# Attention's tiles begun every second place in place of every third

### What does this kernel compute?

```python
# q, k, v: (8, 8, 576, 64)
k_p = k.reshape(B, H, Sp, pool, D).mean(axis=3)
v_p = v.reshape(B, H, Sp, pool, D).mean(axis=3)
scores = scale * np.matmul(q, k_p.transpose(0, 1, 3, 2))
scores = scores - np.max(scores, axis=-1, keepdims=True)
attn = np.exp(scores)
attn = attn / (np.sum(attn, axis=-1, keepdims=True) + 1e-09)
x = np.matmul(attn, v_p)          # -> (4608, 512)
h = x @ w_in;  x = (h * (1.0 / (1.0 + np.exp(-h)))) @ w_out      # 512 -> 2048 -> 512
h = x @ w_in2; x = (h * np.clip(h + 3.0, 0.0, 6.0) / 6.0) @ w_out2
```

### What was edited?

From batch 3 on tile c of a batch begins at `base + 2 * c - 3` in place of `base + 3 * c - 3`. The transposed keys stay at `base - 4` and the first tile at `base - 3`; the second begins at base - 1 (before: base), the last at base + 5 (before: base + 9), and its values come at base + 10 (before: base + 14).

```diff
     if b == 2:
         return U, [U + 2 * c + 1 for c in range(CT)], (1, 2, 4, 5)
     base = U * (b - 1)
-    return base - 4, [base + 3 * c - 3 for c in range(CT)], (1, 2, 4, 5)
+    return base - 4, [base + 2 * c - 3 for c in range(CT)], (1, 2, 4, 5)
```

### What does the profiler show before the change?

One profiled execution on the slowest core, in us unless ns is written; L12 is line 12 of the kernel. 1 busy time (PEld: TensorE's weight loads), 2 busy tenths in 40 slices (PEclk: granted clock), 3 DMA queues, 4 the chain that ended last, 5 costly groups with the idle time before them and its releaser, 6 DMA issues.

```text
span 1645.4 us, 33472 instructions
## 1 busy us (share of the span) xinstructions
PE 1621.3 (99%) x13970; PEld 1591.3 (97%) x13970; DVE 1304.6 (79%) x1981; ACT 739.7 (45%) x956; POOL 378.1 (23%) x495
## 2 busy tenths in 40 slices
PE   8899999999999999999999999999999999999998
PEld 7799999999999999999999999999999999999998
DVE  6886776677677998888888877776778998988896
ACT  4454444344334655555555434444443534433342
POOL 4866644442004400000003611111115200000000
PEclk8899999999999999999999999999999999999999
DMA  8455555555345533333335433333336434444431
GB/s 208 143 154 171 184 167 153 179 178 157 113 158 178 181 129 129 128 129 129 128 129 180 154 129 129 128 129 129 129 141 218 162 123 132 134 136 136 138 131 65
DMA packets 140311, 240.58 MB, mean 146 GB/s; under 512 B 49537, under 2 KB 75137, under 8 KB 140161
## 3 DMA queue, kind: packets, MB, share of 16 engines
q1 hardware_dynamic: 90416, 222.33, 39.8%
q10 hardware_dynamic: 49744, 16.13, 3.9%
HBM read 134.61 MB, written 103.81 MB: 145 GB/s over the span
## 4 chain that ended last, share of the span: by engine, by line
PE 84%; DVE 9%; POOL 3%; DMA 2%; issue 1%; ACT 1%; SPq 0%; DVEq 0%; ACTq 0%
PE zw L765 4%; PE acc L687 4%; PE zw L766 4%; PE zw L767 4%; PE acc L765 4%; PE acc L689 4%; PE acc L767 4%; PE acc L766 4%; PE acc L688 4%; PE xy L687 4%; PE zw L687 4%; PE zw L688 4%; PE zw L689 4%; PE att L687 3%; PE att L689 3%; PE att L688 3%
## 5 line engine op out<-in xcount | busy, mean ns | idle before, releaser
L1096 ACT ACTIVATE g_hi<-g_raw 128x1792 fp32r<-128x1792 f32 x142 | 240.7, 1695 | 144.7 <-DVE g_raw L1366 144.6
L1376 DVE TENSOR_TENSOR g_lo<-g_raw,g_hi 128x1792 fp32r<-128x1792 f32 x142 | 287.8, 2028 | 0.0
L589 POOL TENSOR_TENSOR w_raw<-w_raw 128x256 f32<-128x256 f32 x32 | 37.0, 1156 | 508.0 <-DMA w_raw<-in_moe_w_in_dram 327.2
L1088 ACT ACTIVATE g_raw<-g_raw 128x1024 f32<-128x1024 f32 x71 | 75.1, 1058 | 107.9 <-DMA g_raw<-hidden 107.3
L1342 DVE SCALAR_TENSOR_TENSOR h_buf<-h_relu,h_buf 128x1024 f32<-128x1024 f32 x56 | 73.4, 1310 | 51.2 <-ACT h_relu L1117 49.9
L617 POOL TENSOR_TENSOR kv_stage<-kv_stage 72x256 f32<-72x256 f32 x104 | 81.7, 786 | 131.0 <-DMA kv_stage<-in_v_dram 75.8
L1117 ACT ACTIVATE h_relu<-h_buf,half 128x1024 f32<-128x1024 f32 x56 | 64.5, 1152 | 83.7 <-DVE h_buf L1334 83.6
L1360 DVE TENSOR_TENSOR g_raw<-g_raw 128x256 f32<-128x256 f32 x142 | 62.1, 437 | 49.6 <-ACT g_raw L1088 34.1
L1334 DVE TENSOR_TENSOR h_buf<-zw,u 128x512 f32<-128x512 f32 x72 | 49.5, 688 | 58.4 <-PE zw L689 58.3
L687 PE MATMUL xy<-xr_hi,w_hi 128*128 128x256 f32 x288 | 92.4, 321 | 1.9 <-DVE h_buf L1334 1.8
L687 PE MATMUL att<-xr_hi,w_hi 128*128 128x256 f32 x288 | 82.2, 285 | 4.1 <-DVE w_lo L1466 2.3
(11 more groups left out here) (254 smaller groups left out, 6535.6 us busy)
## 6 DMA issues: line engine op xcount, KB each, us to landing
hidden<-h_buf SPq DMA_DIRECT2D x144, 512.0 KB, 3.0
g_raw<-hidden SPq DMA_DIRECT2D x142, 512.0 KB, 3.3
first_layer_t<-y_out SPq DMA_DIRECT2D x18, 512.0 KB, 4.5
x_raw<-first_layer_t SPq DMA_DIRECT2D x9, 1024.0 KB, 6.2
out_dram<-y_out SPq DMA_DIRECT2D x18, 512.0 KB, 4.1
w_raw<-in_moe_w_in_dram SPq DMA_DIRECT2D x16, 512.0 KB, 6.3
w_raw<-in_moe_w_out_dram SPq DMA_DIRECT2D x16, 512.0 KB, 5.3
kv_stage<-in_v_dram SPq DMA_DIRECT2D x56, 144.0 KB
```

Source lines behind the costliest of these rows:

```text
L1088: nc.scalar.activation(h, h, ACT.Silu).then_inc(g_active, 1)
L1096: nc.scalar.activation(g_hi[slot(n)][:], raw_at(n)[:], ACT.Copy).then_inc(g_rounded, 1)
L1376: nc.vector.tensor_tensor(g_lo[slot(n)][:], raw_at(n)[:], g_hi[slot(n)][:].bitcast(fp32), ALU.subtract)\
```

### What were the times without the change?

| | before |
|---|---|
| time, median of 3 runs | 1644.42 us (1643.4 to 1645.86) |
| the profiled execution: its time | 1647.21 us |
| its span | 1645.4 us |
| TensorE (PE) busy | 1621.3 us, 99% |
| VectorE (DVE) busy | 1304.6 us, 79% |
| ScalarE (ACT) busy | 739.7 us, 45% |
| GpSimd (POOL) busy | 378.1 us, 23% |
| granted TensorE clock, mean | 0.993 |

### What was expected?

The prediction took TensorE to bound the kernel where the change acts. It summed -0.2 us of restarts and about 0.5 us of edge waits to +0.3 us, so 1644.7 us, unchanged (chance 0.83), range 1641.5 to 1648.5 us.

### Did it help?

| | before | after |
|---|---|---|
| time, median of 4 runs | 1643.91 us (1641.88 to 1645.86) | 1652.89 us (1651.38 to 1654.76) |
| the profiled execution: its time | 1647.21 us | 1653.29 us |
| its span | 1645.4 us | 1651.5 us |
| TensorE busy | 1621.3 us | 1617.5 us |
| VectorE busy | 1304.6 us | 1304.4 us |

What follows compares the result with a forecast made beforehand.

Steps and rivals of the forecast that it cites:

- TensorE sets the time where the change acts: Places 31 to 110 of the first layer: TensorE bounds, busy 58.00 of 58.00 us from 168 to 226 us.
- Inside a block the denser spacing costs next to nothing: Tiles two places apart within a block: at most 1.34 us of TensorE idle; no term in the sum.
- At each edge 0 to 0.5 us of wait: Five block edges: TensorE waits for tile 1's scores bank at place 1, 1 us in all, summed as about 0.5.
- Batch 2, already at this spacing, bounds the price: Batch 2's stretch, 110 to 168 us: TensorE idle 1.34 us, an upper bound for the pattern within a block.
- The strongest way to slower: Each edge and dense tile: VectorE falls behind beyond the slack, some 1 us at five blocks, 1650 us; slower 0.09.
- The gain, 0.2 us from two restarts less: Last batch's end: it ends on fewer places, so two restarts after attention fewer, 0.2 us gained.

### Why was the prediction wrong?

**The main cause.** A block has 16 places, and each engine does a place's attention steps in program order. The change moves the scores of a batch's second tile (tile 1) to a block's first place. VectorE's reading of them then stands behind a queue of about 10 us of its work, the last of it the splits of the next block's x. TensorE needs that scores bank again one place later, for the queries of tile 2, and waits 1.1 to 2.0 us at each of the five edges between blocks, 7.7 us in all, beside a measured loss of 9.0 us. With only VectorE's reading put ahead of the last two splits, and everything else as changed, these waits fell to 0.2 us in all and the kernel took 1642.17 us, against 1652.89 us with the change and 1644.17 us without.

**Point by point.**

- *TensorE sets the time where the change acts, and gets no matmul more or less.* Right: before, it was busy without a pause from 168 to 446 us, and the waits that appeared there came out as lost time.
- *Inside a block the denser spacing costs next to nothing.* Right in its result: with the tiles begun two places apart inside the block and none at its edge (at places -3, 1, 3, 5, 7) the kernel took 1644.9 us, ratio to before 1.0004 (0.9994 to 1.0013). It wasn't free of waits (2.5 us in five pieces), but TensorE's attention work took 2.8 us less than before.
- *At each edge 0 to 0.5 us of wait, about 1 us in all.* This is the step that failed. The place, the bank and the mechanism were named (the reading of tile 1's scores behind the splits, the next tile's queries one place later), but the term measured 7.7 us. The prediction laid lengths side by side, 1.9 us of splits and 0.9 us of reading against tile 1's scores and a chunk of 2.9 us, as if VectorE began on the splits when TensorE began on that place. At the second edge it began 2.6 us later, at 234.90 against 232.27 us: VectorE has no idle time from the reading of tile 0's scores on, and the normalization of tile 0 (about 2 us) and two chunk ends lie in that queue as well. From the start of tile 0's scores VectorE freed the bank after 11.04 us; TensorE wanted it after 9.75 us. Over the five edges the first number was 10.8 to 12.5 us; the second was 9.75 us, and 10.56 us at the first edge. The sum also entered this term as about 0.5 us where the text before it had 1 us in all; with 1 us the forecast is 1645.2 us, still far from the result.
- *TensorE's side of the same term.* Before the change a batch's last tile (tile 4) has its probabilities transposed and its values computed at places 13 and 14, just ahead of the edge. With tiles 1 and 2 moved and tiles 3 and 4 left as before, TensorE wanted the bank 0.8 us later at four of the five edges, the waits came to 3.5 us and the kernel took 1648.87 us. The prediction didn't ask what the moved work had been hiding. Of the 4.1 us between 7.7 and 3.5 us of waits this is 3.2; in the rest VectorE's own work was shorter in that execution, for a reason that is not shown.
- *Batch 2, already at this spacing, bounds the price.* It bounds it only away from the edge: batch 2's tiles begin at places 1 to 9 of its block, so no scores lie at place 0.
- *The strongest way to slower, some 1 us at each of five blocks, 1650 us.* At the edges this is what happened, with a wait of 1.5 us in the mean; at the dense tiles inside a block it did not. The prediction named it, gave slower a chance of 0.09, and ended its range at 1648.5 us, below it.
- *The gain, 0.2 us from two restarts less.* The count was right, the size too small. Between two marks that enclose all the changed places (the first split of the next x in block 1, the third in block 7), TensorE goes from a chunk to attention work 74 times before and 72 times after. With the wait gone, by VectorE's other order, this stretch took 328.3 us against 330.05 us before, 1.7 us less, and the kernel was 0.13% faster than before (0.03% to 0.22%). The rows place it in the attention work: with the steps into and out of it, it took about 2.3 us less, and the rest of the stretch some 0.5 us more. Two restarts are a small part of that; that the rest comes from which attention steps now stand beside each other is an argument.

**What the kernel before already showed.** The 11 us could be read from its trace. There, at the second edge, the last split starts at 235.01 us and takes 0.69 us, so it ends 10.05 us after the start of tile 0's scores, and 0.92 us of reading makes 10.97:

```profile
225.65 1.15 PE L822 MATMUL att<-kt,qt 128*128 128x144 f32 x8
```

**The sum of the marked stretch.** The changed kernel took 337.97 us there, 9.7 us more than the one with the other order. Waits are 7.65 - 0.16 = 7.5 us of it, and 1.45 us is a stretch at half clock behind one of the waits, told at the end of the document; some 0.7 us stays over, near what five pauses add if each also breaks the overlap of neighbouring matmuls (a row of 0.28 us is followed after 0.12 us when nothing waits). That last part is an argument, not a measurement. Against the kernel before, the gain of 1.7 us comes off again, and 7.9 us are left.

**VectorE's order.** The scores of tile 1 were written about 3 us before VectorE read them: the reading starts at 236.63 us, behind both splits. Moved ahead of them in the program it starts, counted from tile 0's scores, 1.6 us earlier. The Trainium skill, page "Perfetto Trace Analysis", section "Tensor Engine Instruction (MATMUL, LD_WEIGHTS)", states that ACT, DVE and GPSIMD are strict FIFO. The trace agrees with it here for VectorE (DVE).

### What carries over to other kernels?

Before a step is moved onto a place, put both engines on one clock: from a common event, when does the in-order engine get to the step behind everything queued there, and when does the bounding engine want what the step frees. Comparing lengths of single instructions is not enough, and neither is an average: VectorE was busy only 68% of the time from 168 to 400 us (158.38 of 232 us, after) and still had a queue of about 10 us at each edge. Ask as well what the moved work was hiding where it stood, and where a wait appears try the order of the queue before the placement: here it removed the loss and left a small gain.

### What did the runs show of the hardware that was not expected?

Behind a wait of 1.90 us the granted clock of TensorE fell to half. The timeline of TensorE at the third edge, after:

```profile
296.70 0.86 PE L815 MATMUL att<-ident,q_raw 128*128 128x128 f32 x4 [1.90 <-DVE p_sb L1478]
297.49 1.07 PE L835 MATMUL acc<-ident,p_sb 64*72 64x64 f32 x16
298.50 0.58 PE L687 MATMUL xy<-xr_hi,w_hi 128*128 128x256 f32 x1
298.88 0.41 PE L688 MATMUL xy<-xr_lo,w_hi 128*128 128x256 f32 x1
299.09 0.41 PE L689 MATMUL xy<-xr_hi,w_lo 128*128 128x256 f32 x1
...
300.37 0.31 PE L689 MATMUL xy<-xs_hi,w_lo 128*128 128x256 f32 x1
```

Neighbours stand 0.21 us apart in place of 0.12, and the queries and the transposed probabilities take 1.80 us to the first matmul of the chunk, where the second edge has 1.16 us. The view by stage of the same moments:

```profile
296.00:302.00 6.00, 5.30 (x42) 4.81 (x43) 4.83 (x12) 2.59 (x5) 2.62 (x6) 0.72 0.84 212
298.00:299.00 1.00, 1.00 (x14) 0.84 (x11) 0.97 (x3) 1.00 (x3) 0.92 (x2) 0.50 1.01 292
302.00:308.00 6.00, 6.00 (x67) 5.43 (x67) 3.62 (x8) 2.20 (x5) 2.96 (x6) 1.00 0.22 58
```

The granted clock was 1.00 up to the pause and 0.50 from 298 to 299 us, that is 1.2 in place of 2.4 GHz, and it was back at 1.00 by 302 us. From 296.70 us to the ninth matmul of the chunk at 300.37 us is 3.67 us; at full clock it is 1.16 + 0.22 + 7 x 0.12 = 2.22 us, so this stretch cost 1.45 us on top of the pause's own length. The wait of 1.96 us at the first edge left the clock at 1.00, as did the three shorter ones, and neither the kernel before nor the one without the waits shows a fall between the marks. So the fall goes with a pause in these executions, but the pause's length alone does not decide it.

The page "TensorE: Matmul & The Clock Gate" of the Trainium skill, section "What's actually happening", gives these two levels and ties them to how busy TensorE has been. The trace agrees with the levels.
